# Decay products by a tree on VectorE, rows reloaded in two halves

**Trace summary.** How to read it: one execution, slowest core, us unless ns; L and a number is a source line. 1 busy time by engine, 2 the same in 40 slices (tenths; PEclk the granted TensorE clock), 3 DMA queues, 4 the chain that set the end, 5 groups by cost and what they waited for, 6 DMA issues and landing times.

```text
span 1367.3 us, 19277 instructions
## 1 busy us (share of the span) xinstructions
PE 1132.8 (83%) x5495; PEld 961.8 (70%) x5495; DVE 813.0 (59%) x2300; ACT 631.0 (46%) x1158; POOL 464.5 (34%) x381
## 2 busy tenths in 40 slices
PE   0444348888888888888888888999899999999997
PEld 0444337777777767777777777888788888888886
DVE  6788888788888888988888984112212131212111
ACT  2233333444444444444444432334666666667664
POOL 2144443333333332333333332257333333333332
PEclk9999998899999988999999999999999999999999
DMA  1334442232223233322233223024101010101000
GB/s 37 96 109 127 127 127 75 76 99 76 76 76 99 76 78 76 99 76 76 76 99 76 76 65 87 1 87 122 58 0 47 0 47 1 46 0 46 0 23 24
DMA packets 63086, 91.05 MB, mean 67 GB/s; under 512 B 3985, under 2 KB 52881, under 8 KB 62993
## 3 DMA queue, kind: packets, MB, share of 16 engines
q1 hardware_dynamic: 62992, 89.95, 23.9%
HBM read 60.70 MB, written 29.24 MB: 66 GB/s over the span
## 4 chain that ended last, share of the span: by engine, by line
issue 27%; PE 26%; DMA 18%; DVE 15%; POOL 11%; ACT 1%; SPq 1%; POOLq 0%; DVEq 0%; ACTq 0%
PE gbank L1243 10%; POOL pl L593 9%; DMA rows_scratch<-pk 8%; DMA mm<-rows_scratch 8%; PE ybank L1243 7%; DVE prep L995 5%; DVE prep L871 4%; PE sbank L1260 3%; DMA ytile<-in_w 2%; DVE pk L871 2%; PE xbank L1251 2%; PE xbank L1272 1%; PE xbank L1271 1%; PE xbank L1275 1%; DVE ew L871 1%
## 5 line engine op out<-in xcount | busy, mean ns | idle before, releaser
L1243 PE MATMUL gbank<-xh,slab 128*128 128x512 f32 x1296 | 409.2, 397 | 2.4 <-issue 2.4
L1243 PE MATMUL ybank<-ph,slab 128*128 128x512 f32 x1020 | 340.4, 417 | 4.9 <-ACT ytile L699 4.0
L1243 PEld LDWEIGHTS gbank<-xh,slab 128*128 128x128 f32 x1296 | 244.7, 191 | 52.5 <-issue 2.5
L1243 PE MATMUL gbank<-xl,slab 128*128 128x512 f32 x648 | 255.7, 395 | 0.0
L1243 PEld LDWEIGHTS ybank<-ph,slab 128*128 128x128 f32 x1020 | 202.7, 203 | 46.6 <-issue 5.6
L593 POOL TENSOR_TENSOR pl<-hid,ph 128x512 fp32r<-128x512 f32 x96 | 125.8, 1310 | 268.3 <-ACT ph L808 268.3
L1243 PE MATMUL ybank<-pl,slab 128*128 128x512 f32 x510 | 208.6, 409 | 0.0
L1251 PE MATMUL xbank<-ident,mm 96*128 96x96 f32 x192 | 33.7, 315 | 189.7 <-DMA mm<-rows_scratch 184.5
L1127 DVE SCALAR_TENSOR_TENSOR hid<-gbank,hid 128x512 f32<-128x512 f32 x72 | 49.7, 691 | 214.5 <-ACT hid L799 214.5
L1251 PEld LDWEIGHTS xbank<-ident,mm 96*128 96x128 f32 x192 | 25.5, 182 | 200.6 <-issue 184.0
L538 POOL TENSOR_TENSOR pl<-hid,ph 128x512 fp32r<-128x512 f32 x72 | 96.8, 1344 | 154.7 <-ACT ph L692 154.7
(11 more groups left out here) (138 smaller groups left out, 1831.7 us busy)
## 6 DMA issues: line engine op xcount, KB each, us to landing
rows_scratch<-pk SPq DMA_DIRECT2D x24, 771.0 KB, 5.2
mm<-rows_scratch SPq DMA_DIRECT2D x48, 385.5 KB, 5.2
a_in<-in_a SPq DMA_DIRECT2D x24, 384.0 KB, 6.3
kq_in<-in_kq SPq DMA_DIRECT2D x24, 384.0 KB, 6.1
ytile<-in_w SPq DMA_DIRECT2D x36, 192.0 KB, 2.7
prep<-in_w SPq DMA_DIRECT2D x32, 192.0 KB, 2.6
y_scratch<-ytile SPq DMA_DIRECT2D x7, 768.0 KB, 6.0
v_in<-in_v SPq DMA_DIRECT2D x24, 192.0 KB, 4.7
```

Of the source, the lines that this page charges most:

```text
L1243: last = pe.matmul(out, slab[:, slot + part, cols], x, start=f, stop=l)
```

**Timings so far.**

| what | value |
|---|---|
| time, median of three runs | 1353.83 us |
| the profiled execution, its own time / its span | 1369.43 us / 1367.3 us |
| busy over the span: TensorE, VectorE, ScalarE, GpSimd | 83%, 59%, 46%, 34% |
| 60 to 200 us, VectorE / TensorE busy | 114.4 us / 58.0 us of 140 us |
| 260 to 860 us, VectorE / TensorE busy | 498.9 us / 515.6 us of 600 us |
| granted TensorE clock, 260 to 360 us / 1000 to 1367 us | 0.90 / 1.00 |
| 1000 to 1367 us, TensorE busy | 359.6 us of 367 us |
| starts of row stores in the fill, by the chain | 65.41, 102.54, 140.09, 177.39 us |
| starts of row stores later, by the chain | 422.12, 456.69 us |
| end of a row reload to end of the second half's scores, by the chain | 434.69 to 449.25 us |
| a VectorE operation of two tensors: 96, 384, 768 columns | 0.26, 0.56, 0.96 us |

**Computes.**

```python
# q, k, v, a_re, a_im: (4, 8, 768, 48)
mag = sqrt(a_re * a_re + a_im * a_im)
scale = minimum(mag, 0.999) / (mag + 1e-06)
a_re_n, a_im_n = a_re * scale, a_im * scale
for t in range(S):
    ar, ai = a_re_n[:, :, t, :, None], a_im_n[:, :, t, :, None]
    new_re = ar * S_re - ai * S_im
    new_im = ar * S_im + ai * S_re
    S_re, S_im = new_re + k[t] (outer) v[t], new_im
    y[:, :, t] = einsum('bhd,bhde->bhe', q[:, :, t], S_re)
# x = y as (3072, 384)
xn = x / sqrt(mean(x * x) + 1e-6) * rms_g
x2 = (silu(xn @ w_gate) * (xn @ w_val)) @ w_out       # 384 -> 1536 -> 384
h = x2 @ w_in                                          # 384 -> 2048
out = (maximum(h, 0) + log1p(exp(-abs(h)))) @ w_out2   # 2048 -> 384
```

**Patch.** The work of GpSimd on the decays and rows (the sum of squares, the reordered squares, one of two row products, the keys, the low part of the normalised input) goes to VectorE, or is done in another form there; GpSimd keeps the low parts of weights and hidden values. The decays arrive in time order and are brought to place order when they are scaled; the scan multiplies both inputs. The products over 8 steps are formed by pairs, fours and eights (up the tree) and then the products after each step (down the tree: step 7, 3, 1 and 5, then the even ones), in place of a chain of six single steps and a total. The rows in DRAM have two buffers, and are reloaded by halves of heads, each half waited for by itself. In the fill the first weights of a step are requested ahead of the reload. The gain of the normalisation is applied together with it, before the transpose. The attention stays one step behind. The core of the diff (of the VectorE part only what is added; the code that it replaces is printed above; `newton` to `scale`, the frame and the end of the product are the old operations, cut into functions that are called one by one):

```diff
...
-POOL_FRONT = "s"
-POOL_PREP = "m2 EGw K"
+ACT_PREP = "w2 sc2 nim lnp g0"
 DVE_PREP = (
-    "t z okz okx p sc an scan0 scan1 scan2 okp "
-    + " ".join(f"Eu{i} Ew{i} E{i}" for i in range(5, -1, -1))
-    + " Tu Tw T G0 " + " ".join(f"u{d} w{d} re{d} im{d}" for d in (1, 2, 4, 8))
-    + " Wu Ww Wre Wim g1 g2 g3 g V Cu Cw Cre Cim Ru Rw Rre Rim Rnim wend gsq EGu EG q0 q1 q2 Q"
+    "t z p okz okx sc an scan0 L1u scan1 L1w scan2 L1 okp L2u L2w L2re L2im Tu Tw Tre Tim u1 w1 re1 im1 u2 w2 g1 re2 im2 g2 "
+    "u4 w4 g3 re4 im4 g u8 w8 re8 im8 V Cu Cw Cre Cim F dcol Gu Gw carry Gre Gim D3u D3w D3re D3im "
+    "D1u D1w q D1re D1im D0u D0w D0 K0 K1 Q0 Q"
 )
...
-        U, W, A, E, PR = prep[:, 0:2, :], prep[:, 2:4, :], prep[:, 4:7, :], prep[:, 7:9, :], prep[:, 9, :]
-        eu = sb("eu", [P, 2, NC])
-        ew = sb("ew", [P, 2, NC])
-        tot = sb("tot", [P, 2, NC])
+        SC2, SC, A, E, PR = prep[:, 2, :], prep[:, 3, :], prep[:, 4:7, :], prep[:, 7:9, :], prep[:, 9, :]
+        p2 = sb("p2", [P, 2, BK // 2, NC])
+        p4 = sb("p4", [P, 2, BK // 4, NC])
         ga = sb("ga", [P, 2, NJ, PAD])
...
-            def load_mm(m):
-                after((pk_stored, 16 * (m + 1)), (decayed, m))
+            def load_mm(m, hf, par):
+                after((pk_stored, 16 * (m + 1)), (ys_done[hf], m))
+                heads = slice(hf * HH, (hf + 1) * HH)
                 for z in range(2):
-                    sp.dma_start(mm[z * D:(z + 1) * D, :, :],
-                                 rows_d[z].rearrange("(h d) c -> d h c", d=D)).then_inc(mm_loaded, 16)
-            def store_pk(n):
-                after((dprep.sem, dprep.at("Q", n)), (pprep.sem, pprep.at("K", n)))
-                sp.dma_start(rows_d.rearrange("z (j p) c -> p z j c", p=P), pk[:, :, :, :]).then_inc(pk_stored, 16)
+                    sp.dma_start(mm[z * D:(z + 1) * D, heads, :],
+                                 rows_d[par, z].rearrange("(h d) c -> d h c", d=D)[:, heads, :]).then_inc(
+                                     mm_loaded[hf], 16)
+            def store_pk(n, par):
+                after((dprep.sem, dprep.at("Q", n)))
+                sp.dma_start(rows_d[par].rearrange("z (j p) c -> p z j c", p=P), pk[:, :, :, :]).then_inc(pk_stored, 16)
...
-            def step(n, m, w1=None):
+            def step(n, m, par, w1=None):
+                if w1 is not None:
+                    load_w1(w1)
                 if m is not None:
                     load_v(m)
-                    load_mm(m)
+                    load_mm(m, 0, 1 - par)
+                    load_mm(m, 1, 1 - par)
                 if n is not None:
                     load_kq(n)
                 if w1 is not None:
-                    load_w1(w1)
-                    if not isinstance(n, int) or n + 1 < NU:
-                        load_a(n + 1)
+                    load_a(n + 1)
                     load_w1(w1 + 1)
                     load_w1(w1 + 2)
                 elif n is not None and not (isinstance(n, int) and n + 1 >= NU):
                     load_a(n + 1)
                 if n is not None:
-                    store_pk(n)
+                    store_pk(n, par)
...
-            def s_of(n):
-                pool.wait_ge(afront.sem, afront.at("sq", n))
-                pool.tensor_tensor(front[:, 0, :], front[:, 0, :], front[:, 1, :], ALU.add).then_inc(pfront.sem, 1)
-            def m2_of(n):
-                pool.wait_ge(aprep.sem, aprep.at("sc2", n))
-                pool.tensor_tensor(W[:, 0, :].rearrange("p (j b i) -> p j i b", j=NJ, i=BK), per_step(front[:, 0:1, :]),
-                                   per_step(prep[:, 9:10, :]), ALU.mult).then_inc(pprep.sem, 1)
-            def egw_of(n):
-                pool.wait_ge(dprep.sem, dprep.at("Rnim", n))
-                pool.tensor_tensor(per_step(W), per_step(E), gr_steps(0), ALU.mult).then_inc(pprep.sem, 1)
-            def k_of(n):
-                pool.wait_ge(dprep.sem, dprep.at("EG", n))
-                pool.wait_ge(kq_loaded, 16 * (n + 1))
-                need(pool, pk_stored, 16 * n)
-                pool.tensor_tensor(pk[:, :, :, 0:CH], U.rearrange("p z (j t) -> p z j t", j=NJ),
-                                   blocks(kq_in[:, 0, :]).unsqueeze(1).broadcast_to([P, 2, NJ, CH]),
-                                   ALU.mult).then_inc(pprep.sem, 1)
-            def xl_of(x, par, col):
-                pool.wait_ge(xh_done, x + 2)
-                dst = x_columns(xl, par, col)
-                pool.tensor_tensor(dst, xt[:, :, :], x_columns(xh, par, col).bitcast(F32),
-                                   ALU.subtract).then_inc(xl_done, 1)
...
-            s_of(0)
-            step(0, None)
-            step(1, None)
-            with pool.Fori(0, LEAD - 2) as k:
-                step(k + 2, k, col=k, w1=3 * k)
-            with pool.Fori(0, 2) as t:
-                tile(2 * t, 0)
-                tile(2 * t + 1, 1)
-            tile(4, 0)
-            tile(5, 1, last=True)
+            with pool.Fori(0, F1) as f:
+                w1_lo(f)
+            with pool.Fori(0, NT - 1) as T:
+                tile(T)
+            tile(NT - 1, last=True)
...
+            def sum_of(n):
+                dve.wait_ge(afront.sem, afront.at("sq", n))
+                dve.tensor_tensor(front[:, 0, :], front[:, 0, :], front[:, 1, :], ALU.add).then_inc(s_done, 1)
+            def scaled_a(n):
+                tt(A_at[:, 2:0:-1], by_place(a_in[:, :, :]), by_place(prep[:, 3:4, :]).broadcast_to([P, 2, BK, NC]),
+                   ALU.mult, "sc", n)
+            def scan(n, j):
+                if j == 0:
+                    dve.wait_ge(aprep.sem, aprep.at("sc2", n))
+                cols = slice(j * CH, (j + 1) * CH)
+                tick(dve.tensor_tensor_scan(PR[:, cols], front[:, 0, cols], SC2[:, cols], 1.0, ALU.mult, ALU.mult))
+            def limit_end(n):
+            u8 = prep[:, 0, :].rearrange("p (z k c) -> p z k c", z=2, c=NC)
+            w8 = prep[:, 1, :].rearrange("p (z k c) -> p z k c", z=2, c=NC)
+            u2, w2 = u8[:, :, 0:2, :], w8[:, :, 0:2, :]
+            u1, w1 = u8[:, :, 0, :], w8[:, :, 0, :]
+            e4, w4 = u1.rearrange("p z (j b) -> p z j b", j=NJ), w1.rearrange("p z (j b) -> p z j b", j=NJ)
+            E_7 = E_at[:, :, BK - 1, :].rearrange("p z (j b) -> p z j b", j=NJ)
+            pend = blocks(PR)[:, :, CH - 1]
+            def pairs_re(n):
+                tt(u8, A_even[:, 2:0:-1], A_odd[:, 2:3].broadcast_to([P, 2, BK // 2, NC]), ALU.mult, "an", n)
+            def pairs_im(n):
+                dve.wait_ge(aprep.sem, aprep.at("nim", n))
+                tt(w8, A_even[:, 1:3], A_odd[:, 0:2], ALU.mult)
+            def pairs(n):
+                tt(p2[:, :, :, :], u8, w8, ALU.add, "L1w", n)
+            def fours_products(n):
+                tt(u2, p2[:, :, 0::2, :], p2[:, 0:1, 1::2, :].broadcast_to([P, 2, 2, NC]), ALU.mult, "L1", n)
+                tt(w2, p2[:, ::-1, 0::2, :], p2[:, 1:2, 1::2, :].broadcast_to([P, 2, 2, NC]), ALU.mult)
+            def fours(n):
+                tt(p4[:, 0], u2[:, 0], w2[:, 0], ALU.subtract, "L2w", n)
+                tt(p4[:, 1], u2[:, 1], w2[:, 1], ALU.add)
+            def total_products(n):
+                tt(u1, p4[:, :, 0, :], p4[:, 0:1, 1, :].broadcast_to([P, 2, NC]), ALU.mult, "L2im", n)
+                tt(w1, p4[:, ::-1, 0, :], p4[:, 1:2, 1, :].broadcast_to([P, 2, NC]), ALU.mult)
+            def total(n):
+                tt(ga[:, 0, :, 0:NBK], e4[:, 0], w4[:, 0], ALU.subtract, "Tw", n)
+                tt(ga[:, 1, :, 0:NBK], e4[:, 1], w4[:, 1], ALU.add)
+            def after_products(n, d):
+                src, before = (ga if d in (1, 4) else gb), ("Tim" if d == 1 else f"im{d // 2}")
+                def far(z):
+                    return src[:, z:z + 1, :, d:d + NBK].broadcast_to([P, 2, NJ, NBK])
+                tt(e4, src[:, :, :, 0:NBK], far(0), ALU.mult, before, n)
+                tt(w4, src[:, ::-1, :, 0:NBK], far(1), ALU.mult)
+            def after_sums(n, d):
+                dst = gb if d in (1, 4) else ga
+                tt(dst[:, 0, :, 0:NBK], e4[:, 0], w4[:, 0], ALU.subtract, f"w{d}", n)
+                tt(dst[:, 1, :, 0:NBK], e4[:, 1], w4[:, 1], ALU.add)
+            def turn_of(n):
+                tt(turn[:, :, :], ga[:, :, :, 0], gv[:, :].unsqueeze(1).broadcast_to([P, 2, NJ]), ALU.mult, "im8", n)
+            def scaled_frame(n):
+                tt(scaled[:, :, :], frame[:, :, :], gv[:, :].unsqueeze(1).broadcast_to([P, 2, NJ]), ALU.mult, "Cim", n)
+            def decay_column(n):
+                tick(dve.tensor_copy(pk[:, :, :, 2 * CH], carry[:, :].unsqueeze(1).broadcast_to([P, 2, NJ])))
+            def last_products(n):
+                tt(e4, ga[:, :, :, 1:NBK + 1], scaled[:, 0:1, :].unsqueeze(3).broadcast_to([P, 2, NJ, NBK]),
+                   ALU.mult, "F", n)
+                tt(w4, ga[:, ::-1, :, 1:NBK + 1], scaled[:, 1:2, :].unsqueeze(3).broadcast_to([P, 2, NJ, NBK]),
+                   ALU.mult)
```

(172 more changed lines are left out.)

206 lines of the change are left out of this document (62 added, 144 removed).

**Predicted.** The prediction took a ring of waits through DRAM as the bound, with VectorE next near 30.5 to 31 us. From 1354 us it took 65 us for eighteen steps and 30 us for the fill: 1259 us, range 1215 to 1310 us.

**Effect.** Change in run time: -5.3%.

The changed kernel takes 1284.38 us (median of 4 runs, 1280.12 to 1289.80), the kernel before 1356.24 us in the same series: a ratio of 0.9468, 95% interval 0.9421 to 0.9516. The forecast was 1259 us, with 1215 to 1310 us as the range.

The account below looks back on a forecast made before the run.

Parts of the forecast that it names:

- a ring of waits through DRAM: While rows are prepared: store, reload 5.92 us, TensorE 14.6 us, row tail 6.8 us, next store 4.92 us set the period.
- The fill was forecast to give 30 us: In the fill: weights requested first and the shorter tail together take off 30 us.
- the stretch behind the last row store: From 860 us on: TensorE is nearly full and nothing changes.
- the unlikely rival: Query scaling: strided reads themselves slow, 1.16 us per 128 columns; about 8 us more in 24 steps, near 1400 us; slower 0.07.
- Eighteen steps at 3.5 to 4 us less are about 65 us: Steps preparing rows, after the fill: VectorE becomes the bound near 30.5 to 31 us, saving about 65 us.
- The pieces that the forecast priced: In each step: row tail 2.8 us shorter, first half of the heads landing some 1.5 us before the whole did.
- The tail was priced at 3.9 us: VectorE's row tail: about six operations of 384 columns at 0.56 us, some 3.9 us, saving 2.8 us.
- the overlap that the forecast assumed: Steps preparing rows: TensorE hardly waits at its transposes, keeps full clock more often; VectorE, 28 us of work, becomes the bound.
- the weights' landing leaving the chain: In the fill: weights' landing, 6.04 us, drops out; with the shorter tail 6 us off each of four steps.

**Why the prediction was right in direction and too large in size.**

**What bounded the kernel: right.** The forecast took a ring of waits through DRAM for the bound of each step: the prepared rows are stored and reloaded, TensorE works up to the second half's scores, and VectorE then finishes the next unit's rows (the row tail), which are stored again. It set a period of 34.15 us; TensorE waited 73.8 us for the reload in 16 steps before and 11.9 us in 13 after. The fill was forecast to give 30 us and gave 28.6 us; the stretch behind the last row store to give nothing, and gave 3.7 us.

**The main cause of the gain** is that this ring became shorter: the first half of the rows lands in 3.75 us, where the whole took 5.92 us, and the row tail fell from 6.8 to 4.6 us. The halves are shown by a run: taken back out of the changed kernel, they cost 40 us (1324.7 against 1284.4 us) of the 72 us gained. Put into the old kernel by themselves they gave only 0.9% (1351.8 us, 0.9908), the weights requested first 0.4% (0.9958), and the second row product and the keys moved to VectorE without the tree 0.4% (0.9957). The parts add up to much less than the whole, as each of them alone soon meets another limit: VectorE's decay of the state, which waits for the second half ahead of the mask, or a VectorE that is nearly full (93% once the decay was placed later).

What the tree gives is not shown by a run of its own; it is what is left when the other parts are taken off, and the order of the work on VectorE changed with it. In the tail, the row products and their sum took 2.8 us on VectorE without the tree and its last level takes 1.6 us, but 2.0 us more left the tail because the query scaling was placed ahead of the mask, and the key products cost 1.0 us more beside GpSimd's low part. So of the 2.0 us between a tail of 6.6 us without the tree and one of 4.6 us with the whole change, the tree itself accounts for about 1.2 us. Over a whole period VectorE is busy for 29.1 us (of 33.80 us) with the row product and the keys on it but no tree, and for 27.1 us (of 31.39 us) in the changed kernel, which gives it more work still.

**Why the query scaling was slow: right.** The forecast read 3.49 us for three small operations as a hold-up by GpSimd and the strided read only as the unlikely rival. In the old kernel one of them took 422 ns at least and 1321 ns at the median; with a contiguous read 336 and 1354 ns; with the second row product and the keys taken from GpSimd 425 and 452 ns. The stride is not free: the scaling of 768 columns, which now reads with a stride, takes 1.64 us where 0.96 us did, and the query scaling of 384 columns 0.92 us where a contiguous product takes 0.55 us. These 1.0 us of a period were left out of the forecast. The Trainium skill ("SBUF — State Buffer", "SBUF: two separate sides") calls the port pair that the two engines share an exclusive lock, held for a whole instruction. The trace agrees: with GpSimd's low part cut to 8 columns a key product takes 556 ns in place of 1027 ns. The Trainium skill ("SBUF — State Buffer", "Door 1: The DMA port swizzle", its note on 16-byte lines) also says that a stride beyond four float32 values has a price. The rows agree in direction: with a stride of eight the scaling's least time is 422 ns, without it 336 ns.

**The term that was too large** is "Eighteen steps at 3.5 to 4 us less are about 65 us". It was 46.9 us, 2.76 us in each of 17 periods. A part of this is in the sum: from the mean period of 34.15 us to the forecast 30.5 to 31 us it is only 3.15 to 3.65 us, 57 to 66 us in 18 steps. The pieces that the forecast priced came out at 4.4 us (tail 2.2 us for 2.8 forecast, landing 2.2 us for 1.5), so that their sum fits is luck. The tail was priced at 3.9 us as six operations of 0.56 us, which make 3.4 us; there are seven, and they took 4.6 us, as the two key products took 1.98 us beside GpSimd's low part and not 1.03 us.

The rest is the overlap that the forecast assumed: VectorE, with 28 us of work, would set the period, and TensorE would hardly wait and keep its clock. VectorE's busy time was sized rightly: 86.5% of 31.39 us, that is 27.1 us. What was overlooked is a new wait. In VectorE's order the normalisation came behind the mask, the decay and two levels of products, and TensorE waited for it, 27.4 us in 16 steps. Behind such a wait its clock fell (in one step 0.76 granted over 7 us, with products at 0.43 us apiece in place of 0.22 us), the gates came late, and VectorE waited 38.2 us for them. So the stretch from the landing to the row tail became longer, 17.0 us where it was 15.2 us. Pulling the normalisation ahead of the decay of the state and of a part of those products, with no work added or taken away, brought the period to 28.65 us, the granted clock of this stage from 0.93 to 0.99, and the kernel to 1240.0 us (0.9142 of the kernel before), below the forecast. The other part is the low parts that GpSimd still forms: cut to 8 columns of 512 they give 1.8 us a period (1259.8 us), but only 8 us more (1231.6 us) once the normalisation is early. The two gains share one slack and do not add.

**The fill: right sum, wrong split.** The forecast took most of its 30 us from the weights' landing leaving the chain: 6 us off each of four steps and 6 us off the first two. Measured were 4.5 us off each of the four, 9.5 us off the first two and 1.1 us off the next; that the sums agree is luck. The weights requested first, alone in the old kernel, took the fill's stores from 37.3 to 35.2 us apart and 0.4% off the time: VectorE stood next, busy for 129.0 of 140 us. The halves account for 8.7 us of the 28.6 us, by the run that took them back. That the rest is VectorE's shorter work is likely but was not run by itself.

**What to carry to other kernels.**

When a ring of waits through DRAM is shortened, look at once for the ring next to it: list, for each thing that TensorE waits for, where the other engine's program order puts its maker; here moving four small operations and one of 384 columns was worth 44 us, over half of the 72 us that the whole rewrite had given. A part worth 0.9% alone can be worth 3% beside the others, so judge parts both by putting them in and by taking them out (the reload by halves did so here). Before calling a small operation of VectorE slow, compare its least and its median duration: here a wide gap (422 to 1321 ns) meant a neighbour, and a higher least (422 against 336 ns) its access pattern.

The fastest version tested that forms every low part is the changed kernel with the normalisation earlier, 1239.98 us; with one hidden product placed later besides, it takes the same (1239.53 us).

**What the runs showed of the hardware that was not expected.**

- VectorE operations on two tensors in SBUF were held while GpSimd worked, but those with an operand in PSUM were not: beside a GpSimd product of 1.85 us (482.01 to 483.86 us in the kernel before) the hidden product and the mask took their usual 0.68 and 0.69 us, and the next product of two SBUF tensors ended 0.81 us after GpSimd did.

```profile
482.01 1.85 POOL L505 TENSOR_TENSOR prep<-prep,gr 128x768 f32<-128x768 f32 x1 [0.26 <-DVE gr L975]
```

```profile
482.06 0.68 DVE L1046 TENSOR_TENSOR hid<-gbank,hid 128x512 f32<-128x512 f32 x1
482.95 0.69 DVE L1012 TENSOR_TENSOR at<-sbank,causal 128x512 f32<-128x512 f32 x1 [0.21 <-PE sbank L1260]
483.56 1.11 DVE L871 TENSOR_TENSOR prep<-prep,gr 128x768 f32<-128x768 f32 x1
```

- Short waits on TensorE were enough for a stretch at the lower clock: behind one of 1.48 us, with one of 1.11 us five microseconds earlier, the granted clock was 0.76 over 7 us; where only a wait of 0.76 us stood ahead it stayed at 1.00.
- A transfer of 193 KB of rows, one of four of a reload, landed in 4.0 us from its issue, and one of 386 KB, one of two, in 5.2 us (medians). So halving a reload brought its parts forward by little more than a microsecond each by this measure; in the chain the first half came 2.2 us earlier.
